# Linear attention of three batches in pairs of chunks, with a lent PSUM bank and newly made orders

**Profiler page.** How to read it: one execution, slowest core, us unless ns; L and a number is a source line. 1 busy time by engine, 2 the same in 40 slices (tenths; PEclk the granted TensorE clock), 3 DMA queues, 4 the chain that set the end, 5 groups by cost and what they waited for, 6 DMA issues and landing times.

```text
span 702.6 us, 13447 instructions
## 1 busy us (share of the span) xinstructions
PE 695.7 (99%) x5572; PEld 666.7 (95%) x5572; DVE 445.9 (63%) x859; ACT 202.1 (29%) x386; POOL 83.6 (12%) x125
## 2 busy tenths in 40 slices
PE   8999999999999999999999999999999999999998
PEld 7789999899998999989999999999999999999998
DVE  7998787996769868669587736381644726331212
ACT  3556111441104311153326122242222322222111
POOL 1033000210002100051212304011300201000000
PEclk9999999999999999999999999999999999999999
DMA  9757323313122231071356212011300200010000
GB/s 297 219 150 178 102 87 93 95 52 102 53 85 86 57 97 52 35 216 45 114 130 227 83 55 60 1 49 54 97 18 34 65 3 34 0 35 1 13 22 35
DMA packets 21358, 56.69 MB, mean 81 GB/s; under 512 B 2404, under 2 KB 14824, under 8 KB 21304
## 3 DMA queue, kind: packets, MB, share of 16 engines
q1 hardware_dynamic: 18104, 44.53, 20.5%
q0 software_dynamic: 3056, 11.26, 6.3%
q10 hardware_dynamic: 144, 0.13, 0.1%
HBM read 46.45 MB, written 9.46 MB: 80 GB/s over the span
## 4 chain that ended last, share of the span: by engine, by line
PE 93%; DVE 5%; issue 1%; DMA 1%; ACT 0%; SPq 0%; DVEq 0%
PE bank L1222 55%; PE bank L1228 9%; PE bank L1232 9%; PE bank L1229 9%; PE bank L1266 3%; PE bank L1306 2%; PE bank L1301 2%; PE bank L1457 1%; PE bank L1291 1%; PE bank L1471 1%; PE bank L1340 1%; PE bank L1254 1%; DVE fwd L969 1%; DMA decay_k_q<-in_akq 1%; DVE sm L987 1%
## 5 line engine op out<-in xcount | busy, mean ns | idle before, releaser
L1222 PE MATMUL bank<-ut_hi,w_c 128*128 128x384 f32 x576 | 162.5, 338 | 0.0
L1169 DVE SCALAR_TENSOR_TENSOR hidden_lo<-bank,hidden_hi 128x384 fp32r<-128x384 f32 x96 | 53.3, 555 | 156.8 <-ACT hidden_hi L889 156.3
L1222 PEld LDWEIGHTS bank<-ut_hi,w_c 128*128 128x128 f32 x576 | 105.3, 188 | 0.5 <-issue 0.5
L889 ACT ACTIVATE hidden_hi<-bank 128x384 fp32r<-128x384 f32 x96 | 47.2, 492 | 198.2 <-PE bank L1222 197.9
L1222 PE MATMUL bank<-ut_lo,w_c 128*128 128x384 f32 x288 | 96.3, 334 | 0.0
L1228 PE MATMUL bank<-w_c_hi,hidden_hi 128*128 128x384 f32 x258 | 86.3, 335 | 0.0
L1229 PE MATMUL bank<-w_c_lo,hidden_hi 128*128 128x384 f32 x258 | 86.2, 334 | 0.0
L1222 PE MATMUL bank<-w_sg_hi,vn_hi 128*128 128x384 f32 x192 | 66.2, 345 | 0.0
L1222 PE MATMUL bank<-w_sg_hi,vn_lo 128*128 128x384 f32 x192 | 64.2, 334 | 0.0
L1222 PE MATMUL bank<-w_sg_lo,vn_hi 128*128 128x384 f32 x192 | 64.2, 334 | 0.0
L1232 PE MATMUL bank<-w_c_hi,hidden_lo 128*128 128x384 f32 x258 | 58.6, 334 | 0.0
(11 more groups left out here) (206 smaller groups left out, 1367.5 us busy)
## 6 DMA issues: line engine op xcount, KB each, us to landing
decay_k_q<-in_akq SPq DMA_DIRECT2D x19, 673.8 KB, 5.1
x_scratch<-x_half SPq DMA_DIRECT2D x8, 579.0 KB, 3.7
out_tiles<-u_kept SPq DMA_DIRECT2D x24, 192.0 KB, 2.0
values<-in_v SPq DMA_DIRECT2D x18, 192.0 KB, 5.1
x_quarters<-x_scratch SPq DMA_DIRECT2D x16, 168.9 KB, 3.4
raw_first_a<-in_w_first SPq DMA_DIRECT2D x3, 768.0 KB, 8.5
raw_first_b<-in_w_first SPq DMA_DIRECT2D x3, 768.0 KB, 4.8
raw_weights_b<-in_w_second SPq DMA_DIRECT2D x3, 768.0 KB, 5.9
```

The source lines that it names most:

```text
L889: nc.scalar.activation(hid[0][:, i % 4, :], HB[i % 2][:, 0:HS], ACT.Relu).then_inc(hhi_done, 1)
L1169: nc.vector.scalar_tensor_tensor(out=hid[1][:, i % 4, :], in0=HB[i % 2][:, 0:HS], scalar=0.0, in1=f32(hid[0][:, i % 4, :]), op0=ALU.max, o ...
L1222: ins = nc.tensor.matmul(dst, a, c, start=start and n == 0, stop=stop and n == len(passes) - 1)
```

**Timings so far.**

| what | before |
|---|---|
| median of 3 runs | 707.87 us |
| the profiled execution's own time | 704.36 us |
| span in its trace | 702.6 us |
| TensorE (PE) busy | 695.7 us (99%) |
| VectorE (DVE) busy | 445.9 us (63%) |
| ScalarE (ACT) busy | 202.1 us (29%) |
| GpSimd (POOL) busy | 83.6 us (12%) |
| granted TensorE clock | 1.0 in all 40 slices |
| the chain that ended last | PE 93%, DVE 5%, issue 1%, DMA 1% |

**Task.**

```python
# 1: attention with a decaying state: 8 heads of 48, token by token
state = alpha[:, :, t, :, None] * state + einsum('bhd,bhe->bhde', k[:, :, t], v[:, :, t])
y[:, :, t] = einsum('bhd,bhde->bhe', q[:, :, t], state)
# 2: a gated block; y is laid out as x (4, 768, 384); w_in is 384 x 1024, w_sg 768 x 768
u, v = split(gelu(x @ w_in)); v_n = layer_norm(v) * g_ln
x = x + (u * (einsum('ts,bsd->btd', w_sg, v_n) + b_sg)) @ w_out
# 3: Fourier mixing and a channel block; w_ch1 is 384 x 1536
u = x + real(fft(fft(x, axis=1), axis=2)); un = layer_norm(u)
out = u + relu(un @ w_ch1) @ w_ch2
```

**Patch.** In batches 1 to 3, "turn", "scores" and "out" each take two chunks (three pairs in a batch). Decayed keys and queries, turned keys and masked scores get a second buffer; the decay of a whole chunk is kept in a tile of its own by one more small VectorE copy per chunk. The gated block keeps four banks of its own; the fifth (bank 3) is lent: it holds half of the scores of the odd chunk, and x 1, v 0 and the odd s products when no scores are in it. The gated product has one buffer in place of three, and its low half ("lo") is a step of its own, as are "mask", "add" and "copy". The lists of the start and of phase 1 are new. The functions that PE runs for batch 0 are cut out of the one for the other batches, with the same matmuls.

```diff
+P1_ORDER = ([("x", 2), ("x", 3), ("x", 4), ("load", 1), ("v", 0), ("x", 5), ("v", 1), ("prep", 1), ("v", 2)]
+            + [("load", 2), ("v", 3), ("v", 4), ("query", 1), ("v", 5), ("mask", 0), ("turn", 0), ("mask", 1), ("u", 0)]
+            + [("add", 0), ("u", 1), ("load", 3), ("carry", 1), ("u", 2), ("scores", 0), ("u", 3), ("prep", 2), ("u", 4)]
+            + [("u", 5), ("u", 6), ("copy", 0), ("out", 0), ("query", 2), ("u", 7), ("s", 0), ("add", 1), ("copy", 1)]
+            + [("lo", 0), ("s", 1), ("lo", 1), ("prep", 3), ("carry", 2), ("s", 2), ("turn", 1), ("query", 3), ("lo", 2)]
+            + [("s", 3), ("mask", 2), ("load", 4), ("copy", 2), ("mask", 3), ("scores", 1), ("add", 2), ("carry", 3), ("out", 1)]
+            + [("prep", 4), ("query", 4), ("add", 3), ("copy", 3), ("lo", 3), ("s", 4), ("add x", 0), ("load", 5), ("lo", 4)]
+            + [("prep", 5), ("s", 5), ("lo", 5), ("query", 5), ("carry", 4), ("load", 6), ("turn", 2), ("s", 6), ("lo", 6)]
+            + [("s", 7), ("lo", 7), ("mask", 4), ("scores", 2), ("mask", 5), ("end", 0), ("add", 4), ("carry", 5), ("next x", 0)]
+            + [("next prep", 0), ("next x", 1), ("copy", 4), ("out", 2), ("copy", 5), ("next query", 0)])
+ATTENTION_STEPS = ("load", "prep", "query", "turn", "scores", "mask", "out", "add", "carry", "copy")
...
+FIRST_DVE = ([("prep", 0), ("query", 0), ("prep", 1), ("scores", 0), ("query", 1), ("prep", 2), ("scores", 1), ("query", 2), ("x", 0)]
+             + [("prep", 3), ("split", 0), ("query", 3), ("scores", 2), ("prep", 4), ("x", 1), ("scores", 3), ("split", 1), ("out", 3)]
+             + [("query", 4), ("x", 2), ("prep", 5), ("query", 5), ("v", 0), ("carry", 4), ("scores", 4), ("scores", 5), ("out", 4)]
+             + [("carry", 5), ("v", 1), ("next prep", 0), ("x", 3), ("next query", 0), ("x", 4), ("v", 2), ("x", 5), ("v", 3)]
+             + [("v", 4), ("next prep", 1), ("v", 5), ("next query", 1), ("v end", 0), ("split", 5), ("v end", 1)])
...
+FIRST_PE = ([("scores", 0), ("out", 0), ("x", 0), ("scores", 1), ("out", 1), ("x", 1), ("scores", 2), ("v", 0), ("scores", 3)]
+            + [("out", 2), ("out", 3), ("x", 2), ("v", 1), ("x", 3), ("u", 4), ("scores", 4), ("scores", 5), ("u", 2)]
+            + [("out", 4), ("out", 5), ("v", 2), ("x", 4), ("v", 3), ("x", 5), ("v", 4), ("v", 5), ("u", 0)]
+            + [("u", 6), ("u", 7), ("u", 3), ("next turn", 0), ("u", 5), ("u", 1)])
...
+P1_FIRST = ([("copy", 0), ("mask", 0), ("scores", 0), ("load", 1), ("mask", 1), ("prep", 2), ("add", 0), ("carry", 1), ("s", 0)]
+            + [("lo", 0), ("query", 2), ("s", 1), ("add", 1), ("lo", 1), ("out", 0), ("s", 2), ("prep", 3), ("scores", 1)]
+            + [("copy", 1), ("carry", 2), ("lo", 2), ("s", 3), ("lo", 3), ("query", 3), ("turn", 1), ("mask", 2), ("mask", 3)]
+            + [("add", 2), ("copy", 2), ("copy", 3), ("carry", 3), ("load", 2), ("load", 3), ("add", 3), ("load", 4), ("prep", 4)]
+            + [("load", 5), ("query", 4), ("s", 4), ("lo", 4), ("carry", 4), ("s", 5), ("lo", 5), ("out", 1), ("add x", 0)]
+            + [("s", 6), ("prep", 5), ("query", 5), ("lo", 6), ("turn", 2), ("s", 7), ("mask", 4), ("mask", 5), ("lo", 7)]
+            + [("copy", 4), ("next prep", 0), ("load", 6), ("end", 0), ("add", 4), ("carry", 5), ("out", 2), ("next x", 0), ("scores", 2)]
+            + [("next x", 1), ("copy", 5), ("next query", 0)])
+P1_FIRST_PE = ([("scores", 0), ("s", 0), ("out", 0), ("s", 1), ("s", 2), ("s", 3), ("o", 0), ("o", 1), ("turn", 1)]
+               + [("o", 2), ("scores", 1), ("out", 1), ("s", 4), ("s", 5), ("o", 3), ("s", 6), ("o", 4), ("s", 7)]
+               + [("turn", 2), ("o", 5), ("scores", 2), ("o", 6), ("o", 7), ("next x", 0), ("next x", 1), ("out", 2)])
...
-        GB = bank[0:5]
         SC, KY = bank[5:7], bank[7]
-        HB, ACC, FB = bank[0:2], bank[2:5], bank[5:8]
+        GB, LENT = [bank[0], bank[1], bank[2], bank[4]], bank[3]
+        TURNED, SCORED = (bank[6], bank[7]), ((bank[5], bank[6]), (bank[7], LENT))
+        STATED = (bank[5], bank[6])
+        HB, ACC, FB = [bank[0], bank[3]], GB[1:4], bank[5:8]
...
-            return first_bank("v", t)[0] if b == 0 else GB[(NT + t) % 5]
+            if b == 0:
+                return first_bank("v", t)[0]
+            return GB[t % 4] if t else LENT
 
         def u_bank(b, i):
-            return first_bank("u", i)[0] if isinstance(b, int) and b == 0 else GB[(2 * NT + i) % 5]
+            return first_bank("u", i)[0] if isinstance(b, int) and b == 0 else GB[(i + 2) % 4]
 
         def x_bank(b, t):
-            return bank[3] if b == 0 else GB[t % 5]
+            if b == 0 or t == 1:
+                return LENT
+            return GB[0] if t in (0, NT - 1) else GB[t - 1]
+
+        def s_bank(i):
+            return LENT if i % 2 else GB[0]
+
+        def y_tile(n, t):
+            return yn[n % 2][:, t, :] if t < NT - 1 else yn_last[n % 2][:]
+
+        def y_bank(c):
+            return KY if c % 2 == 0 else STATED[0] if c < NT - 1 else STATED[1]
+
+        def turned(n, c):
+
+            return NK * n + min(c, NK)
+
+        def lent_before(b, step, i):
+
+            steps = [x for x in (P1_FIRST_PE if b == 0 else P1_ORDER) if x[0] == "scores" or x[0] == "s" and x[1] % 2]
+            before = [x for x in steps[:steps.index((step, i))] if x[0] != step]
+            return before[-1][1] if before else None
...
+            def attend(n, step, p):
+                c, b = 2 * p, n - 1
+                i = NT * n + c
+                if step == "turn":
+                    if n == 1 and p == 0:
+                        pe.wait_ge(sm_done, 2 * NT)
+                    pe.wait_ge(yn_done, i)
+                    if p > 0:
+                        pe.wait_ge(st_done, states(n, c))
+                    for k in range(c, min(c + 2, NK)):
+                        pe.wait_ge(kd_done, NT * n + k + 1)
+                        turn_keys(TURNED[k % 2], kd[k % 2])
+                if step == "scores":
+                    pe.wait_ge(yn_done, i)
+                    pe.wait_ge(st_done, states(n, c))
+                    last = lent_before(b, "scores", p)
+                    pe.wait_ge(xlo_done, NT * b + (NT if b == 0 else 2))
+                    need(pe, vg_done, NT * b + 1 if b else 0)
+                    need(pe, sb_done, 8 * b + (last + 1 if last is not None else 0))
+                    pe.wait_ge(kn_done, turned(n, c + 1))
+                    pe.wait_ge(qk_done, i + 1)
+                    score(kd[0], qu[0], SCORED[0])
+                    pe.wait_ge(kn_done, turned(n, c + 2))
+                    pe.wait_ge(kd_done, i + 2)
+                    pe.wait_ge(qk_done, i + 2)
+                    score(kd[1], qu[1], SCORED[1])
+                if step == "out":
+                    for k in range(2):
+                        pe.wait_ge(val_in[k], 16 * (HT * b + p + 1))
+                    pe.wait_ge(sm_done, 2 * i + 1)
+                    keys_on_values(STATED[0], kn[0], val[:, 0])
+                    pe.wait_ge(sm_done, 2 * i + 2)
+                    if c + 1 < NK:
+                        keys_on_values(STATED[1], kn[1], val[:, 1])
+                    pe.wait_ge(sm_done, 2 * i + 3)
+                    if c > 0:
+                        pe.wait_ge(std_done, NK * n + c)
+                    for g in range(G):
+                        if c > 0:
+                            state_on_queries(y_bank(c), g, qu[0], std[:, 0])
+                        values_on_scores(y_bank(c), g, sm[0], val[:, 0], c == 0)
+                    pe.wait_ge(sm_done, 2 * i + 4)
+                    if c + 1 < NK:
+                        pe.wait_ge(st_done, states(n, c + 1))
+                    for g in range(G):
+                        values_on_scores(y_bank(c + 1), g, sm[1], val[:, 1], True, False)
+                    pe.wait_ge(std_done, NK * n + c + 1)
+                    for g in range(G):
+                        state_on_queries(y_bank(c + 1), g, qu[1], std[:, 1], False, True)
...
+                if step == "carry":
                     dve.wait_ge(st_done, states(n, c))
+                    dve.wait_ge(total_done, i - NT + 1)
+                    dve.wait_ge(y_done, 2 * (i - 1))
+                    decay_state(c, total[:, c % 2, :].unsqueeze(2))
+                if step == "mask":
+                    mask_scores(i, sm[c % 2], SCORED[c % 2])
+                if step == "add":
+                    add_state(n, c, STATED[c % 2])
...
+                if i % 2:
+                    pe.wait_ge(xlo_done, NT * b + NT)
+                    last = lent_before(b, "s", i)
+                    if b < B - 1 and last is not None:
+                        pe.wait_ge(sm_done, 2 * (NT * (b + 1) + 2 * last + 2))
+                product(s_bank(i)[:, 0:HS],
```

More of the change, by code:

```diff
@@ L50 @@
 TB = (2, 0, 1)
+NK = NT - 1
 PIECE = 1536
 EPS = 1e-6
[L59 to L66, removed]
@@ new lines @@
```

(213 more changed lines are left out.)

169 lines of the change are left out of this document (81 added, 88 removed), and 4 rows, old and new, of the table FIRST_ACT.

**Forecast.** The prediction took TensorE as the bound where the change acts: 707.9 - 2.6 - 0.7 + 4.8 = 709.4 us, taken as 708.8 us since VectorE may hide part of the holes; range 704.0 to 713.5 us.

**After the run.** Run time stayed within half a per cent, up by 0.45%.

| what | before | after |
|---|---|---|
| median of 20 runs each | 705.80 us (704.09 to 708.91) | 709.07 us (708.00 to 710.50) |
| ratio | | 1.0045, 95% interval 1.0033 to 1.0057 |
| span in the trace | 702.6 us | 708.0 us |

The account below looks back on a forecast made before the run.

Parts of the forecast that it names:

- time can only come from how closely TensorE's work is packed: Where the change acts, TensorE was taken as the bound and no matmul is removed, so only its packing could change the time.
- returns and holes: Switches from attention to s products, 2.6 us saved in batches 0 to 2; TensorE idle in attention pairs, 4.8 us added.
- 0.9 us of loss: Whole kernel: net slowdown from 707.9 to 708.8 us, after allowing that VectorE may hide part of TensorE's added idle time.
- Each return from attention costs 0.2 us, 13 are saved, 2.6 us: s products behind attention take 3.32 against 3.12 us; pairs save about five in batch 0, four each in batches 1 and 2.
- A hole of 0.9 us in the second pair: Between second pair's scores and out, TensorE idles 0.9 us per batch while VectorE does masks, state's sum and decays.
- 0.7 us in the third pair, behind the addition of x: In each batch's third pair, x's addition stands on VectorE ahead of the state's sum; estimated cost 0.7 us.
- 4.8 us that the prediction charged for holes in three batches: TensorE's idle time in the second and third pairs, 1.6 us a batch, three batches.
- 0.7 us of waiting late in batch 0, which may go too: TensorE waits an estimated 0.7 us where batch 0's chain runs over VectorE, 116.53 to 122.09 us; this may vanish.
- the prediction's terms for batch 0: Batch 0: about five switches from attention saved at 0.2 us, 0.7 us of waiting removed, 1.6 us of idle time added.
- The start and the four banks cost nothing: The start stays bound by VectorE's scans; in the rest of phase 1 four banks in turn do as well as five.
- The feared slow end: Lent bank ties s products to masks and scores to gated products: about 1 us more per pair, 9 us, giving 718 us.

**Why the prediction came out right in its number and wrong in its reasons.**

**The main cause.** The changed kernel is 0.45% slower (709.07 against 705.80 us) because its tiles behind the attention's region lie 128 bytes further from the weights (modulo 256), and TensorE's matmuls of those tiles with the weights then start about 2.4 ns further apart (some 176 in place of 173.5 ns at 384 columns). Of this the prediction had no term: from its step that time can only come from how closely TensorE's work is packed it went to returns and holes alone, and took the pace of the matmuls within a group as given. The changed kernel with 128 more unused bytes there, and nothing else altered, took 702.66 us in place of 708.88 us; the kernel before with 128 unused bytes took 711.78 us in place of 704.61 us. An estimate from the differences of the intervals between matmuls (a second trace of the changed kernel against the one with the 128 more bytes), times the number of matmuls, gives the size: v 216 x 4.2 ns, u 288 x 1.7, s 576 x 2.4, o 288 x 2.5, first product of stage 3 864 x 1.7, second 864 x 2.7, together 7.3 us against 6.2 us measured.

**The lists themselves are a gain.** With the placement put right, the pairs and new orders are faster than the kernel before: 702.66 against 704.61 us, ratio 0.9975 (0.9965 to 0.9986), some 2 us. The prediction had summed them to 0.9 us of loss (or 1.5 us, before it let VectorE hide a part). So the forecast of 708.8 us, no change that counts, met the measured 709.07 us by luck, as three errors nearly cancelled: 6.2 us of placement that it did not see; lists that it had as a loss of 0.9 us where they gain some 2 us; and a start from 707.87 us, the median of three runs of the kernel before, where twenty runs have 705.80 us. They sum to 6.2 - 2.9 - 2.1 = 1.2 us too low, against 0.3 us measured; the two kernels lay 3.3 us apart in the first runs and 4.3 us on the chip where both were run again.

**"Each return from attention costs 0.2 us, 13 are saved, 2.6 us": right in kind, the price not confirmed.** The chain gives such a product 3.32 us and others 3.12 us. Counted from a product's first start to the start of what follows it, the difference is about half: in the kernel before, six of the eight s products of a batch stood right behind attention work and took 3.23 us (one 3.33 us); in the changed kernel with the placement put right, three do (two of them behind turned keys) and take 3.21 to 3.25 us; all others take 3.12 us in both. From the first x group of batch 1 to that of batch 3 pass 170.56 us there, against 173.31 us before: 2.75 us for two batches, where the prediction had 1.6 us for their returns and 3.2 us of holes against it. The intervals from start to start, summed by what TensorE reads, put 1.0 us of this into the v, u, s and o products and 1.8 us into attention's own groups (turned keys 1.35, scores 1.10 and masked scores with values 0.88 us less, the others 1.5 us more). How much of that 1.8 us belongs to returns, and how much to larger groups, is not shown.

**"A hole of 0.9 us in the second pair": mis-sized, about 0.2 us.** The prediction set two masks, the state's sum and two decays, 3.84 us by its rows, against TensorE's own work in that stretch, without saying where in it the masks start. VectorE in that stretch of the changed kernel with the placement put right (timeline: start us, us, what; in brackets its idle time before and what ended it):

```profile
177.38 1.29 DVE L1040 TENSOR_TENSOR sm<-bank,constants 128x512 f32<-128x512 f32 x2 [1.37 <-PE bank L1348]
178.58 1.28 DVE L1040 TENSOR_TENSOR sm_odd<-bank,constants 128x512 f32<-128x512 f32 x2
179.78 0.55 DVE L1051 TENSOR_TENSOR state<-bank,state_decayed 112x384 f32<-112x384 f32 x1
180.36 0.72 DVE L1033 TENSOR_TENSOR state_decayed<-state,chunk_decay 48x192 f32<-48x192 f32 x2
```

and TensorE's chain beside it (start us, us, what):

```profile
153.13 0.85 PE bank L1356 x32
...
176.26 1.99 PE bank L1348 x32
178.24 1.05 PE bank L1356 x32
...
180.91 1.15 PE bank L1371 x40
182.06 0.68 PE bank L1363 x16
```

The first chunk's mask starts at 177.38 us, while TensorE is still at the second chunk's scores (until 178.25 us). The decayed state of the odd chunk is there at 180.36 + 0.72 = 181.08 us; TensorE, busy with the even chunk's y and the odd chunk's values, takes it up only at 182.06 us. So VectorE's 3.7 us run beside TensorE's work. What is left is the keys-on-values group (L1356), 1.05 us here and 0.85 us in the first pair, whose scores and out have other work between them: 0.2 us.

**"0.7 us in the third pair, behind the addition of x": near, but not in every batch.** What TensorE waited for from batch 1's first x group to batch 3's, in that kernel (total us, times, longest):

```profile
PE bank L1316 <- DVE x_lo L1117: 0.5, 1, 0.5
```

One wait of 0.5 us, at a v product of batch 2; the chain in front of it does run over VectorE from the addition of x (206.36 us) by the state's sum and its decay to x's low half, as said. Of the 4.8 us that the prediction charged for holes in three batches, the trace thus shows 0.5 us as waits in the two batches that lie in this stretch, and 0.2 us in each second pair.

**"0.7 us of waiting late in batch 0, which may go too": mis-sized, 0.3 us.** The kernel before shows one wait of TensorE there, for the masks (timeline: start us, us, what; in brackets the idle time before it):

```profile
123.64 0.39 PE L1301 MATMUL bank<-state_decayed,qu 112*64 112x96 f32 x4 [0.26 <-DVE sm L987]
```

It is gone in the changed kernel with the placement put right, but TensorE has others in batch 0, the longest ahead of the second pair's y:

```profile
96.92 0.55 PE L1363 MATMUL bank<-state_decayed,qu_odd 112*64 112x96 f32 x6 [0.58 <-issue]
```

From batch 0's first s product to batch 1's first x group pass 57.06 us there against 57.62 us before: 0.56 us gained, where the prediction's terms for batch 0 (1.0 + 0.7 - 1.6 us) come to 0.1 us.

**"The start and the four banks cost nothing": held.** Batch 1's first x group starts at 125.24 us with the placement put right; in two traces of the kernel before it starts at 125.37 us and, with a wait of 1.4 us for values from memory that the first does not have, at 126.06 us. From batch 3's first x group to the first product of stage 3, where four banks in turn work without attention, pass 73.03 us, against 72.98 and 73.15 us before. The feared slow end, 1 us in each of nine pairs for the lent bank, did not come: one wait of scores for a gated product, 0.3 us in batch 0, is all of it that the trace's list of waits shows. Stage 3 itself is 0.7 to 0.8 us longer than in the two traces of before, 0.5 us of it in one wait for its hidden tile; the rest is not explained.

**What to carry to other kernels.**

A change of schedule that alters the size of one buffer also moves every buffer behind it: pad the region so that the later tiles keep their places before timing the schedule, or time the old schedule with the same shift. When every stage of a trace is longer by one small percentage, those that the change does not touch too, compare the intervals between equal instructions before looking for waits; here the busy shares were 99% in both, and idle time made up 1.1 us of the 6.5 us lost behind batch 3's first x group. If the pace differs, move the tiles of one operand relative to those of the other by small paddings; here 128 unused bytes were worth 6 us either way.

**What the runs showed of the hardware that was not expected.**

At a granted clock of 1.0, the upper of its two levels (2.4 GHz), TensorE's 384-column products of float32 tiles (allotted as the type fp32r) kept one of two paces: 173.5 ns with intervals of nearly one length (173 or 174 ns for over nine in ten in the s products), or about 176 ns with a spread, where most of them lie from 173 to 177 ns and one in six at 181 or 182 ns. Shifts of the tiles against the weights by 0 and 256 bytes gave the first, by 128 bytes the second (the halves of the gated product went the same way at -2,816 and -2,944 bytes); shifting both by 128 bytes gave the first. Transposes of 128 columns (109 ns) and the 194-column products of the Fourier stage (92 ns) showed no such difference, nor did VectorE's scans (1.23 us in both).

The Trainium skill (SBUF — State Buffer, sections "SBUF: two separate sides" and "A bandwidth-pool intuition that's wrong (but worth ruling out)") says that PE never waits on anyone in SBUF and has a second, independent read port for weights. Taken as a rule on speed, that does not account for these runs: 711.78 against 704.61 us with places alone changed. The Trainium skill's section "Operand start alignment" of SBUF — State Buffer asks only for a multiple of the element size; all places here keep that.

Which accesses get in each other's way is not settled. The simplest rule, that a matmul is slow where its two operands lie 128 bytes apart modulo 256, does not cover at least one case: the third weight tile of stage 3's first product lies among the moved tiles, so with the 128 bytes in the kernel before it moves with the other operand; yet the three matmuls with it started 177.1, 174.3 and 175.2 ns apart, against 173.7, 173.3 and 173.3 ns unmoved. Whether the writes of other engines or the neighbours in TensorE's pipeline take part in it was not tried, nor were shifts other than 128 and 256 bytes.
